# The next tile's row of maxima made inside the first tile, and the mix products moved into the setup

## The edit

It changes only the setup and tile 0. The maxima of tile 1's scores were taken in two reductions, of chunks 0 to 2 before the exponentials of tile 0 and of chunks 3 to 5 with the first behind them, and the row was finished between the first three ReLU steps; now one reduction takes chunks 0 to 3, chunks 4 and 5 are joined singly, and the row's last steps stand at chunks 3, 5 and 7 of tile 0. All 16 mix products are made in the setup, alpha's products for them by ScalarE (4 blocks of 128 columns) and GpSimd (12). Three of the casts of weights that stood before and between the exponentials move behind them. The exponentials of tile 1 start one chunk later; two instead of three of its attends stand among the chunks of tile 0; and tile 0 ends its first MLP with the order and the direct `y_hi` that the last tile had.

```diff
@@ where steps of tile 0 stand in the stages of the first MLP (chunk index: step)
-    FIRST_EXP_AT = {9: 0, 10: 1, 11: 2, 12: 3, 13: 4, 14: 5}
-    FIRST_LO_AT = {10: 0, 11: 1, 12: 2, 13: 3, 14: 4}
-    FIRST_ATTEND_AT = {13: 0, 14: 1, 15: 2}
-    MIX_AT = {3: (8, 9), 4: (10, 11), 5: (12, 13), 6: (14, 15)}
-    MIX_SPLIT_AT = 8
-    FIRST_SUMS_AT = 8
+    FIRST_EXP_AT = {10: 0, 11: 1, 12: 2, 13: 3, 14: 4, 15: 5}
+    FIRST_LO_AT = {11: 0, 12: 1, 13: 2, 14: 3, 15: 4}
+    FIRST_ATTEND_AT = {14: 0, 15: 1}
+    FIRST_SUMS_AT = 9
+    FIRST_MAX_AT = {3: 0, 5: 1, 7: 2}
@@
-        next_max, sums0_turned = y_full, running_max[0:SQ, :]
+        sums0_turned = y_full[0:SQ, :]
@@ GpSimd
-            def weigh_rows(i):
+            def weigh_rows(i, factors, dst):
...
-                nc.gpsimd.tensor_tensor(dst, src, by, ALU.mult).then_inc(down0_weighed, 1)
+                return nc.gpsimd.tensor_tensor(dst, src, by, ALU.mult)
...
             for i in range(PIECES):
-                weigh_rows(i)
+                weigh_rows(i, one_less, down_full).then_inc(down0_weighed, 1)
+            for i in range(1, PIECES):
+                pool.wait_ge(down0_weighed, i + 1)
+                weigh_rows(i, alpha_sb, w_raw[1]).then_inc(down0_scaled, 1)
             first_down_lo(0)
             first_up_lo(0)
+            first_up_lo(1)
             first_down_lo(1)
-            first_up_lo(1)
+            first_up_lo(2)
             first_down_lo(2)
-            first_up_lo(2)
+            first_up_lo(3)
             first_down_lo(3)
-            first_up_lo(3)
...
             subtract_max(0)
+            sum_exponentials(0)
             queries_lo(2)
-            sum_exponentials(0)
@@ ScalarE
-            def scale_rows(j):
+            def first_scaled(j):
...
-            scale_rows(0)
-            scale_rows(1)
+            first_scaled(0)
+            first_scaled(1)
             scores_to_sbuf(0, KC - 3)
-            for j in range(2, CH // 2):
-                scale_rows(j)
+            first_scaled(2)
+            first_scaled(3)
             scores_to_sbuf(0, KC - 2)
-            first_down_hi(0)
             max_to_sbuf()
             scores_to_sbuf(0, KC - 1)
-            first_up_hi(0)
             for c in range(KC + 1):
...
-                if c in (1, 3):
-                    first_down_hi(1 + c // 2)
+                if c == 1:
+                    first_down_hi(0)
                 if c in (2, 4):
-                    first_up_hi(c // 2)
-            first_down_hi(3)
+                    first_up_hi(c // 2 - 1)
+            first_down_hi(1)
+            first_up_hi(2)
+            first_down_hi(2)
             first_up_hi(3)
             attended_hi(0)
-            for j in range(CH // 2, 3 * CH // 4):
-                scale_rows(j)
-            relu_hi(0, 0)
-            for j in range(3 * CH // 4, CH):
-                scale_rows(j)
-            second_hi(0)
...
+            first_down_hi(3)
+            act.wait_ge(mix_mul, 1)
+            nc.scalar.copy(mix_hi[:], mix_ps).then_inc(mix_hi_made, 1)
+            for f in range(LAG):
+                relu_hi(0, f)
+                second_hi(f)
@@ VectorE
-            def next_chunk_max(half):
...
+            def first_next_max():
+                dve.wait_ge(scores_out, KC - 2)
+                nc.vector.tensor_reduce(running_max, s_sb[:, 0:KC - 2, :].rearrange("p c n -> p n c"), AX.X,
+                                        ALU.max).then_inc(chunk_max_done, KC - 3)
@@ divide
-                if last(t):
+                if first(t) or last(t):
                     nc.vector.tensor_tensor(y_hi[:], ps_y1[:], inv_sb[:], ALU.mult).then_inc(y_hi_made, 1)
@@ tile, VectorE
-                    if first(t) and f == MIX_SPLIT_AT:
...
+                    if first(t) and f in FIRST_MAX_AT:
+                        token_max(0, FIRST_MAX_AT[f])
@@ setup, VectorE
             first_token_max()
-            next_chunk_max(0)
+            first_next_max()
             dve.wait_ge(max_row0_made, 1)
...
-            next_chunk_max(1)
+            chunk_max(0, 4)
             attended_lo(0)
-            token_max(0, 0)
+            dve.wait_ge(q_split, 1)
             dve.wait_ge(sums0_made, 1)
             first_sums_turned()
             relu_lo(0, 0)
-            token_max(0, 1)
+            chunk_max(0, 5)
             relu_lo(0, 1)
-            token_max(0, 2)
             relu_lo(0, 2)
+            dve.wait_ge(mix_hi_made, 1)
+            nc.vector.tensor_tensor(mix_lo[:], mix_ps, f32(mix_hi[:]), ALU.subtract).then_inc(mix_split, 1)
@@ TensorE
-                pe.wait_ge(down0_scaled, j + 1)
+                if j < CH // PIECES:
+                    pe.wait_ge(down0_begun, j + 1)
+                elif j % (CH // PIECES) == 0:
+                    pe.wait_ge(down0_scaled, j // (CH // PIECES))
...
-                    for j in MIX_AT.get(f, ()) if first(t) else ():
-                        step = mix(j)
...
-                if last(t):
+                if first(t) or last(t):
                     for f in range(LAG):
                         up_by_hi(t, 1, f)
                     for f in range(LAG):
                         up_by_lo(t, 1, f)
...
-            for j in range(CH // 2):
+            for j in range(3 * CH // 4):
                 mix(j)
             for c in range(KC):
                 first_attend(c)
+                if c < 2:
+                    mix(3 * CH // 4 + 2 * c)
+                    step = mix(3 * CH // 4 + 2 * c + 1)
+                    if c == 1:
+                        step.then_inc(mix_mul, 1)
                 if c >= 1:
                     first_sums(c - 1)
```

More of the change, by code:

```diff
@@ L192, in attention_mlp_kernel @@
         down0_scaled = sem("down0_scaled")
+        down0_begun = sem("down0_begun")
         down0_weighed = sem("down0_weighed")
@@ L358, in keys_values_lo @@
                                         ALU.subtract).then_inc(v_lo_made, 1)
-            def weigh_rows(i):
+            def weigh_rows(i, factors, dst):
                 chunks = CH // PIECES
-                src, dst = (w[:, piece(i)].rearrange("p (j c) -> p j c", j=chunks) for w in (w_raw[1], down_full))
-                by = one_less[:, i * chunks:(i + 1) * chunks].rearrange("p (j o) -> p j o", o=1).broadcast_to(
+                src, dst = (w[:, piece(i)].rearrange("p (j c) -> p j c", j=chunks) for w in (w_raw[1], dst))
+                by = factors[:, i * chunks:(i + 1) * chunks].rearrange("p (j o) -> p j o", o=1).broadcast_to(
                     [P, chunks, C])
-                nc.gpsimd.tensor_tensor(dst, src, by, ALU.mult).then_inc(down0_weighed, 1)
+                return nc.gpsimd.tensor_tensor(dst, src, by, ALU.mult)
             def first_up_lo(i):
@@ L420, in _ @@
             pool.wait_ge(w_in[1], DMA)
+            pool.wait_ge(alpha_in, DMA)
             pool.wait_ge(alpha_made, 1)
             for i in range(PIECES):
-                weigh_rows(i)
+                weigh_rows(i, one_less, down_full).then_inc(down0_weighed, 1)
+            for i in range(1, PIECES):
+                pool.wait_ge(down0_weighed, i + 1)
+                weigh_rows(i, alpha_sb, w_raw[1]).then_inc(down0_scaled, 1)
             first_down_lo(0)
             first_up_lo(0)
+            first_up_lo(1)
             first_down_lo(1)
-            first_up_lo(1)
+            first_up_lo(2)
             first_down_lo(2)
-            first_up_lo(2)
+            first_up_lo(3)
             first_down_lo(3)
-            first_up_lo(3)
             for i in range(PIECES):
@@ L519, in first_down_hi @@
                 nc.scalar.copy(down_hi[0][:, piece(i)], down_full[:, piece(i)]).then_inc(down0_hi_made, 1)
-            def scale_rows(j):
+            def first_scaled(j):
                 if j == 0:
                     act.wait_ge(alpha_in, DMA)
-                act.wait_ge(down0_weighed, j // (CH // PIECES) + 1)
+                    act.wait_ge(down0_weighed, 1)
                 nc.scalar.activation(w_raw[1][:, cols(j)], w_raw[1][:, cols(j)], ACT.Copy,
-                                     scale=alpha_sb[:, j:j + 1]).then_inc(down0_scaled, 1)
+                                     scale=alpha_sb[:, j:j + 1]).then_inc(down0_begun, 1)
             def relu_hi(t, f):
@@ L559, in tile @@
                         second_hi(W2_HI_AT[f])
-                    if first(t) and f == MIX_SPLIT_AT:
-                        act.wait_ge(mix_mul, 1)
-                        nc.scalar.copy(mix_hi[:], mix_ps).then_inc(mix_hi_made, 1)
                 nc.scalar.activation(warm_out[:], warm[:], ACT.Gelu_apprx_sigmoid)
@@ L687, in token_max @@
                     dve.wait_ge(chunk_max_done, b * (KC - 1) + (KC - 1))
-                    nc.vector.transpose(squares, next_max[:] if first(b) else running_max).then_inc(max_steps, 1)
+                    nc.vector.transpose(squares, running_max).then_inc(max_steps, 1)
                 elif part == 1:
@@ L773, in divide @@
                 dve.wait_ge(y_made, t + 1)
-                if not last(t):
```

(15 more changed lines are left out.)

## The program it belongs to

```python
kv_flat = kv_pool.reshape(B, -1, C) @ w_sr
k = v = kv_flat
s = scale * (q @ k.transpose(0, 2, 1))
s = s - s.max(-1, keepdims=True)
a = np.exp(s)
a /= a.sum(-1, keepdims=True) + 1e-09
x = a @ v
h = x @ w_in
g = np.maximum(h, 0.0) + alpha * np.minimum(h, 0.0)
y = g @ w_out
h = y @ w_in2
g = h * (1.0 / (1.0 + np.exp(-1.702 * h)))
out = g @ w_out2
```

## Baseline

| | before |
| --- | --- |
| time, median of 3 | 1300.88 us |
| profiled execution: time, span | 1300.69 us, 1298.9 us |
| busy over the span: TensorE, VectorE, ScalarE, GpSimd | 99%, 76%, 70%, 32% |
| TensorE busy, of 20 us: 0 to 20, 20 to 40 | 14.91, 18.17 us |
| TensorE busy, of 10 us: 40 to 50, 50 to 60, 60 to 70, 70 to 80, 80 to 90 | 8.21, 10.00, 10.00, 9.11, 10.00 us |
| granted clock of TensorE: 40 to 50, 50 to 60 | 0.83, 1.00 |
| GpSimd busy, of 10 us: 40 to 50, 50 to 60, 60 to 70 | 5.07, 9.00, 9.86 us |

### Its profile

The page is one execution under the profiler, slowest core; times in us unless marked ns, Lnnn a source line. Parts: engine busy times, 40 slices in busy tenths (PEclk is TensorE's granted clock), DMA queues, the critical chain, the costliest instruction groups (busy, mean ns, idle before and its releaser), DMA issues.

```text
span 1298.9 us, 19648 instructions
## 1 busy us (share of the span) xinstructions
PE 1285.3 (99%) x5642; PEld 1053.7 (81%) x5642; DVE 980.7 (76%) x1733; ACT 912.8 (70%) x1590; POOL 410.6 (32%) x319
## 2 busy tenths in 40 slices
PE   7999999999999999999999999999999999999998
PEld 5678888888888888888888888888888888888886
DVE  7886877867768778687687786877867778778765
ACT  5766777777667776777777767777777667776765
POOL 4735224053151340522504315224053151340400
PEclk9999999999999999999999999999999999999999
DMA  9000000000000010000000100001000000000000
GB/s 381 19 17 25 25 8 32 16 16 32 8 24 24 8 32 8 24 24 16 24 24 8 32 8 24 24 8 32 16 16 32 8 24 24 8 24 8 17 17 9
DMA packets 17935, 36.81 MB, mean 28 GB/s; under 512 B 3456, under 2 KB 3584, under 8 KB 17280
## 3 DMA queue, kind: packets, MB, share of 16 engines
q1 hardware_dynamic: 17632, 36.54, 8.2%
q10 hardware_dynamic: 288, 0.07, 0.0%
HBM read 30.22 MB, written 6.39 MB: 28 GB/s over the span
## 4 chain that ended last, share of the span: by engine, by line
PE 95%; DVE 2%; ACT 1%; DMA 1%; POOL 0%; issue 0%; SPq 0%; DVEq 0%; POOLq 0%; ACTq 0%
PE ps_y L850 14%; PE ps_y L854 14%; PE ps_y L851 14%; PE ps_h L854 13%; PE ps_h L850 13%; PE ps_h L851 13%; PE ps_s L850 2%; PE ps_s L854 2%; PE ps_x L854 2%; PE ps_x L851 2%; PE ps_x L850 2%; PE ps_s L851 2%; DMA kv_raw<-kvT 1%; DVE a_lo L745 0%; DVE g_lo L750 0%; DVE y_full L671 0%
## 5 line engine op out<-in xcount | busy, mean ns | idle before, releaser
L750 DVE SCALAR_TENSOR_TENSOR g_lo<-ps_h,g_hi 128x512 fp32r<-128x512 f32 x384 | 262.6, 689 | 194.1 <-ACT g_hi L531 188.8
L385 POOL TENSOR_TENSOR s_sb<-s_sb,max_sb 128x512 f32<-128x512 f32 x138 | 178.6, 1332 | 680.4 <-DMA max_sb<-max_row 680.4
L535 ACT ACTIVATE g_full<-ps_h 128x512 f32<-128x512 f32 x384 | 229.7, 599 | 189.9 <-PE ps_h L854 179.3
L531 ACT ACTIVATE g_hi<-ps_h 128x512 fp32r<-128x512 f32 x384 | 226.2, 595 | 149.4 <-PE ps_h L854 148.9
L850 PE MATMUL ps_y<-g_hi,down_hi 128*128 128x512 f32 x768 | 299.7, 390 | 0.1
L854 PE MATMUL ps_y<-g_lo,down_hi 128*128 128x512 f32 x768 | 299.0, 389 | 0.0
L851 PE MATMUL ps_y<-g_hi,down_lo 128*128 128x512 f32 x768 | 298.8, 389 | 0.0
L760 DVE TENSOR_TENSOR g_lo<-g_full,g_hi 128x512 fp32r<-128x512 f32 x384 | 263.0, 690 | 43.1 <-ACT g_hi L539 36.5
L397 POOL TENSOR_TENSOR exp_sum<-exp_sum,s_sb 128x512 f32<-128x512 f32 x92 | 140.7, 1529 | 90.1 <-ACT s_sb L504 89.5
L854 PEld LDWEIGHTS ps_y<-g_lo,down_hi 128*128 128x128 f32 x768 | 144.2, 188 | 30.5 <-DVE g_lo L760 0.4
L850 PEld LDWEIGHTS ps_y<-g_hi,down_hi 128*128 128x128 f32 x768 | 144.3, 188 | 30.2 <-issue 0.5
(11 more groups left out here) (170 smaller groups left out, 1719.0 us busy)
## 6 DMA issues: line engine op xcount, KB each, us to landing
kv_raw<-kvT SPq DMA_DIRECT2D x12, 512.0 KB, 7.1
inv_sb<-inv_row SPq DMA_DIRECT2D x24, 256.0 KB, 3.0
outT<-out_sb SPq DMA_DIRECT2D x24, 256.0 KB, 2.0
q_raw<-qT SPq DMA_DIRECT2D x23, 256.0 KB, 2.7
max_sb<-max_row SPq DMA_DIRECT2D x23, 256.0 KB, 3.1
w_raw<-w_out SPq DMA_DIRECT2D x1, 1024.0 KB, 8.5
g_full<-w_in1T SPq DMA_DIRECT2D x1, 1024.0 KB, 10.5
w_raw<-w_in SPq DMA_DIRECT2D x1, 1024.0 KB, 12.5
```

The lines of the kernel that those rows point to most:

```text
L385: nc.gpsimd.tensor_tensor(s_sb[:, c, :], s_sb[:, c, :], max_sb[:], ALU.subtract).then_inc(diff_done, 1)
L531: nc.scalar.activation(g_hi[:, f % RING, :], ps_h[:, f % RING, :], ACT.Relu).then_inc(act_done, 1)
L535: nc.scalar.activation(g_full[:, f % RING, :], ps_h[:, f % RING, :], ACT.Gelu_apprx_sigmoid).then_inc(act_done, 1)
L750: nc.vector.scalar_tensor_tensor(g_lo[:, f % RING, :], ps_h[:, f % RING, :], 0.0, f32(g_hi[:, f % RING, :]), ALU.max, ALU.subtract).then_i ...
```

## On the chip

New time over old: 1.0026, so close to no change.

| | before | after |
| --- | --- | --- |
| time, median of 10 runs | 1300.58 us (1300.41 to 1300.91) | 1303.91 us (1303.50 to 1304.28) |
| ratio to before, 95% interval | | 1.0026 (1.0016 to 1.0035) |
| profiled execution: time, span | 1300.69, 1298.9 us | 1303.81, 1302.0 us |
| TensorE busy over the span | 1285.3 us | 1285.3 us |

The change makes the kernel 3.3 us slower. In the profiled executions TensorE is busy for the same 1285.3 us, so the whole difference is time in which it waits. The first view shows where: single rows of the timeline of the kernel after, in the columns known from the earlier trace rows.

A forecast was written before the change was run, and what follows sets the result against it. TensorE is full from about 75 us, so the GELU start counts, held by tile 1's row of maxima: first exponential 60.0 plus 13.2 gives 73.2, gain 1.5, less half a microsecond for clock: 1299.9 us, range 1297.2 to 1301.9.

The forecast's parts named there:

- the time of the row: VectorE, tile 0: row_max at about 54.2 us against 50.6, landing at 58.6, first exponential at 60.0 against 58.69.
- step from an earlier GELU stage to an earlier end: GELU start at 73.2 us, a gain of 1.5 us; a fallen clock may take half a microsecond, leaving 1.0.
- how early tile 0 reaches its GELU stage: TensorE is full from about 75 us with unchanged work, so this start counts; before, about 74.7 us.
- gains up front: Start of tile 0: TensorE's 1.79 us wait for x_lo goes; first up products run some 2.5 us earlier.
- The exponentials of tile 0: Ahead of the first up products: the exponential loop was to be about 0.5 us shorter.
- The fall of the clock from 40 to 50 us: TensorE's granted clock, 0.83 over that stretch before, was to cost up to 1.5 us less.
- VectorE's ReLU part of chunk 7: Tile 0: estimated to end at 51.2 us, with the row's last steps behind it.
- The copies: Row's last step on VectorE: three copies taken at the 2.63 us measured before while GpSimd was busy.
- the DMAs: From row_max at about 54.2 us to landing at 58.6: two DMAs of 1.3 and 3.1 us.
- From the first exponential to the GELU stage: Tile 1's first exponential to GELU start: 13.2 us against 16.0, with one relu fewer (1.7) and y_lo hidden.
- strongest way to slower: Copies and queries' cast wait longer for GpSimd, row lands at 61 us, clock falls behind the wait: 1302.5 us.
- all of slower: Whole kernel: chance 0.11 of slower, beside 0.27 faster and 0.62 within 0.2%.

## Review

### Why the forecast was wrong

The forecast was 1299.9 us, a gain of 1.0 us; measured was a loss of 3.3 us. The main cause of the loss is that the row of maxima of tile 1 is made 5.4 us later on VectorE. Moved alone into the kernel before, the row's three steps made the row 7.0 us later and cost 5.8 us (1306.26 against 1300.44 us); taken earlier in the changed kernel they give back 2.4 of its 3.3 us, and with GpSimd's old order (the low part of the queries ahead of the sum of the exponentials) as well nothing of the loss is left (1300.26 against 1300.38 us). Without the row's steps touched, that order of GpSimd gives back 0.6, which the intervals don't set apart from nothing.

The step of the forecast that failed is the time of the row: made at 54.2 us and read by the first exponential at 60.0, it said; measured were 55.98 and 62.07. A term that it put at nothing adds to it, TensorE's wait for the low part of the queries, 1.3 us. And its step from an earlier GELU stage to an earlier end doesn't hold in full: a kernel that came 1.8 us early there kept only 0.1 us of it. One by one:

- **What counts was to be how early tile 0 reaches its GELU stage.** Not quite right. TensorE's work is unchanged, 1285.3 us, but the GELU stage's start explains 1.4 us (its first lo pass at 77.01 us, which is comparable to 76.1 since four hi passes of 0.23 us are done ahead of it, against 74.68); another 1.3 us is a wait behind it, for the low part of the queries. The diff put that behind the sum of the exponentials on GpSimd, the forecast left it out, and it was a term of its own. In the kernel before, this order alone costs nothing (ratio 1.0001, 0.9992 to 1.0011); in the changed kernel GpSimd's chain, which starts with the row's landing, is 3.4 us late. Undone there it gave back 0.6 us, as another wait of 0.5 us took its place. An early GELU start isn't kept either: with the row's steps taken early and GpSimd's old order, the row was made at 53.5 us, 0.7 before the forecast's, and the stage came 1.8 us earlier than in the kernel before, more than the 1.5 forecast, yet by the medians the time was only 0.1 us below it; 0.9 us went in the next wait, for a low part that VectorE makes in the GELU stage. So a row on time would hardly have brought the gain of 1.0 us.
- **The gains up front were to start the up products 2.5 us earlier.** The mechanism (the reduction out of the way of the low part of x) was right, the size was 1.4 us: their lo pass starts at 42.02 instead of 43.39 us, without the 1.79 us wait. The exponentials of tile 0 were to be 0.5 us shorter, and they were (10.43 us instead of 10.86 from their start to the first up pass), but they began 0.9 us later (30.95 against 30.04 us), since the reduction of four chunks in front of them took 3.77 us, where that of three had taken 1.91. The forecast's sum put this term at nothing, though the trace before had the price: its other reduction of four took 3.80 us. The fall of the clock from 40 to 50 us did go (0.83 to 1.00), and the same 0.83 came back from 60 to 70 us, behind the 3.35 us wait.
- **The row was to be made at 54.2 us, to land at 58.6, and the first exponential to start at 60.0.** The mechanism was right, but this term is mis-sized, and with 2.1 us it is the largest of the misses: 55.98, 60.7 and 62.07 us. The chain of waits after shows VectorE all but without a pause from 43.5 us until the row is made (start, length, what):

```profile
44.14 1.18 DVE s_sb L657
...
47.31 0.62 DVE pooled L677
...
49.62 0.67 DVE g_lo L739
50.29 1.49 DVE q_hi L631
51.78 0.60 DVE g_lo L739
...
52.41 0.55 DVE parts_max L668
...
52.99 1.21 DVE parts_max L668
...
54.23 1.23 DVE parts_max L668
```

  VectorE's ReLU part of chunk 7 was to end at 51.2 us and ended at 52.4. ScalarE had its high part ready at 50.7, and VectorE itself was the limit: the change put a maximum, a transpose, a reduction and the low part of `mix` among the chunks (1.2, 0.6, 0.5 and 0.2 us of this chain), beside the 1.5 us cast of the queries, which stands ahead of chunk 7 in both kernels. The copies were taken at 2.63 us and took 3.04; the DMAs at 4.4 us and took 4.7.
- **Those copies are short work in a queue.** Their 3.04 us are 0.55, 1.21 and 1.23 us, and the last two are about as long as one of GpSimd's subtractions for the second MLP's weights, 1.3 us, which ran without a break beside them. In a later tile, with GpSimd idle, all three took 0.55 us; in the kernel before with the row late, the third took 0.18 us, begun just after GpSimd had finished. Made on ScalarE they took 0.66 us, and the kernel was 1.9 us over the one before instead of 3.3. The Trainium skill, page "SBUF — State Buffer", section "Who interferes with whom", says that a copy of VectorE that uses both port pairs and a GpSimd instruction shut each other out for a whole instruction. The trace agrees with it: two of three copies last about one GpSimd instruction each.
- **From the first exponential to the GELU stage, 13.2 us.** It took 14.0 (62.07 to the comparable 76.1). This had the right size nearly: 16.0 before.
- **The forecast's strongest way to slower** named the right mechanism (the copies wait for GpSimd, the row lands at 61 us, the clock falls behind the wait) with 1302.5 us, but all of slower got a chance of 0.11. The row landed at 60.7. What it lacked was the wait for the low part of the queries, 1.3 us.

The misses add up: first exponential 2.1 us, the stage behind it 0.8, the wait for q_lo 1.3, together 4.2 us, against the 4.3 us between a gain of 1.0 and a loss of 3.3.

What the rest of the change brings is not clear of the noise: with the row's steps early and GpSimd's old order the ratio is 0.9998 (0.9988 to 1.0007). The rest (the mix products out of tile 0, the earlier low part of x, the hi-first order) was not taken apart.

### What to carry to other kernels

When an engine off the critical path makes something that goes through two DMAs and a third engine, its deadline is the time of the last reader less the whole route: 6.1 us here from the row to the first exponential. Before putting its steps later, add up that engine's own queue up to there; VectorE's 76% over the span was 98% from 40 to 50 us in the changed kernel, and that queue set the row. And read reordered lines on an idle-looking engine as terms of the sum: GpSimd's exchanged pair cost nothing in the kernel before and made a wait of 1.3 us behind a late start.

### What was not expected of the hardware

- A maximum over chunks took 1.91 us for three chunks (1536 values a partition) and 3.77 us for four (2048). The other reduction of four, before, took 3.80 us, with GpSimd busy for the first 2.4 us of it, while the one after ran beside GpSimd throughout. So GpSimd beside it does not seem to set that length; what does was not tried.
- TensorE's clock fell to its lower level, 1.2 of 2.4 GHz (a granted clock of 0.50 over 46 to 48 us in the kernel before), for some microseconds behind most of its longer waits: after 1.79 us of waiting (0.83 over 40 to 50 us before), after 3.35 us (0.83 over 60 to 70 us after), after 3.7 us with the late row alone (0.68 over that stretch), and after 2.1 us with the row's steps early and GpSimd's old order (0.83 over 50 to 60 us). It did not always: with the row's steps alone taken earlier, the same wait of 2.1 us left it at 1.00 over 50 to 60 us, and with the late row alone in the kernel before the same wait of 1.8 us left it at 1.00 over 40 to 50 us. So the length of the wait alone does not tell whether the clock falls.
- The 2 KB store of the row took 1.3 us in six of the eight traces, 1.5 us in one and 3.1 us in another, where it was issued 3 us earlier beside the same work. Why was not tried.
